# Attention and MLP in one kernel: two maxima tiles of each pair as 64-row products around the tails' products with v, and an early load of the fourth pair's X

**Profile.** The page is one execution under the profiler, slowest core; times in us unless marked ns, Lnnn a source line. Parts: engine busy times, 40 slices in busy tenths (PEclk is TensorE's granted clock), DMA queues, the critical chain, the costliest instruction groups (busy, mean ns, idle before and its releaser), DMA issues.

```text
span 488.6 us, 7547 instructions
## 1 busy us (share of the span) xinstructions
PE 479.5 (98%) x2499; PEld 402.5 (82%) x2499; DVE 362.6 (74%) x566; ACT 255.4 (52%) x383; POOL 179.0 (37%) x208
## 2 busy tenths in 40 slices
PE   7899999999999999999999999999999999999997
PEld 7677888888888888888888878888888888888885
DVE  6866877786787678677866446999998899888731
ACT  4666776777687777767777343133223222222221
POOL 6855164336435542643460012233343121122110
PEclk9999999999999999999999999999999999999999
DMA  8306454535454454545433112233333233322232
GB/s 282 95 15 171 129 166 99 171 133 162 120 147 147 117 175 125 170 99 162 138 94 97 26 46 34 48 67 85 82 70 79 36 68 68 81 55 59 61 73 89
DMA packets 101006, 50.57 MB, mean 104 GB/s; under 512 B 90280, under 2 KB 90280, under 8 KB 99048
## 3 DMA queue, kind: packets, MB, share of 16 engines
q1 hardware_dynamic: 100152, 50.00, 38.5%
q10 hardware_dynamic: 816, 0.10, 0.1%
HBM read 33.33 MB, written 4.79 MB: 78 GB/s over the span
## 4 chain that ended last, share of the span: by engine, by line
PE 92%; DMA 2%; DVE 2%; ACT 1%; POOL 1%; SPq 1%; issue 1%; POOLq 0%; DVEq 0%; ACTq 0%
PE ps L1017 24%; PE ps L1045 20%; PE ps L1031 20%; PE ps L984 17%; PE ps L955 8%; PE ps L999 4%; DMA X<-x_in 2%; POOL X L379 1%; DVE nm L735 1%; SPq L281 0%; ACT p_main L548 0%; DVE X L676 0%; DVE X L702 0%; ACT QK L504 0%; DVE X L681 0%
## 5 line engine op out<-in xcount | busy, mean ns | idle before, releaser
L735 DVE TENSOR_REDUCE nm<-ps 128x1 fp32r<-128x576 f32 x144 | 108.1, 755 | 56.8 <-PE ps L955 54.8
L1017 PE MATMUL ps<-p_main,V 128*128 128x288 f32 x512 | 145.4, 406 | 0.0
L548 ACT ACTIVATE p_main<-ps 128x576 f32<-128x576 f32 x128 | 83.2, 650 | 47.4 <-PE ps L984 45.8
L379 POOL TENSOR_TENSOR X<-X,rope 128x1152 f32<-128x1152 f32 x28 | 73.5, 2644 | 91.6 <-DVE w_lo L752 89.1
L1017 PEld LDWEIGHTS ps<-p_main,V 128*128 128x128 f32 x512 | 90.1, 190 | 13.7 <-ACT p_main L548 0.2
L984 PE MATMUL ps<-QK 128*128 128x288 f32 x320 | 95.8, 380 | 0.8 <-ACT p_main L548 0.5
L1031 PE MATMUL ps<-w_hi,KB 128*128 128x512 f32 x288 | 91.4, 390 | 0.0
L1045 PE MATMUL ps<-w_hi,QK 128*128 128x512 f32 x288 | 91.0, 389 | 0.0
L984 PEld LDWEIGHTS ps<-QK 128*128 128x128 f32 x320 | 57.6, 189 | 20.8 <-issue 5.7
L984 PE MATMUL ps<-KB 128*128 128x288 f32 x320 | 67.8, 293 | 0.0
L569 ACT ACTIVATE X<-ps,neg_max 128x1024 f32<-128x1024 f32 x18 | 20.1, 1119 | 83.1 <-DVE neg_max L773 83.1
(11 more groups left out here) (87 smaller groups left out, 574.6 us busy)
## 6 DMA issues: line engine op xcount, KB each, us to landing
X<-x_in SPq DMA_DIRECT2D x14, 1152.0 KB, 5.1
V<-oe SPq DMA_DIRECT2D x213, 32.0 KB, 1.9
V<-v_in SPq DMA_DIRECT2D x32, 160.0 KB, 2.8
out<-X SPq DMA_DIRECT2D x18, 256.0 KB, 2.3
w_raw<-w_in SPq DMA_DIRECT2D x16, 256.0 KB, 3.0
xT<-oe SPq DMA_DIRECT2D x16, 144.0 KB, 2.4
inv<-inv_rows SPq DMA_DIRECT2D x16, 144.0 KB, 3.0
xT<-oe SPq DMA_DIRECT2D x16, 128.0 KB, 2.3
```

Source lines behind the costliest of these rows:

```text
L379: nc.gpsimd.tensor_tensor(x, x, rope[:, :, :], ALU.mult).then_inc(done, 1)
L548: nc.scalar.activation(dst[:, :].rearrange("p (b c) -> p b c", b=2), score_ps[:, :, 0:HALF], ACT.Exp, scale=SCALE).then_inc(exp_done, 1)
L735: nc.vector.tensor_reduce(nm[g][:, at:at + 1], src[:, :, 0:HALF], AX_XY, ALU.max, negate=True)\
L1017: ins = nc.tensor.matmul(o_ps[a][:, half, 0:HALF], v, p[:, half * HALF:(half + 1) * HALF], start=(k == 0), stop=(k == 9))
```

**Starting point.**

| What | Before |
|---|---|
| Time, median of 3 runs | 489.78 us |
| Profiled execution: its time, its span | 490.39 us, 488.6 us |
| Busy: TensorE, VectorE, ScalarE, GpSimd | 98%, 74%, 52%, 37% |
| Granted TensorE clock, mean | 0.999 |
| Chain of waits that ended last, TensorE's share | 92% |
| Tails' products (L999), starts in two following pairs | 182.95 and 199.79 us |
| Products for maxima (L955), 128 x 288 | 260, 304 ns each |
| Tails' products with v (L999), eight of them | 1.24 us |
| Reductions (L735), 128 x 576 | 144, 755 ns each |
| Low part of the weights (L752), one | 0.75 us |
| X from HBM, 1,152 KB, to landing | 5.1 us |

**Reference program.**

```python
# q, k, v: (4, 8, 576, 64) float32
def attention(q, k, v):
    q, k = rotate(q), rotate(k)                     # x1 cos - x2 sin, x1 sin + x2 cos
    scores = matmul(q, k.T) / sqrt(64)
    scores = scores - max(scores, axis=-1)
    p = exp(scores)
    return matmul(p / (sum(p, axis=-1) + 1e-9), v)

x = attention(q, k, v)                              # as 2304 tokens x 512
h = x @ w_in                                        # 512 x 1024
solu = h * softmax(h)
ln = (solu - mean(solu)) / sqrt(var(solu) + 1e-6) * g_ln
out = ln @ w_out                                    # 1024 x 512
```

**Change tried.**

- The fourth pair's X goes to its own place in xT, with a load issued directly behind the third pair's. The later loads into the X buffers count one use less.
- From the fourth pair on (JOINT = 3), the maxima of the last main tile of a and of the last main tile of b are computed together: for each half of the keys, one product of 64 rows for a and one for b (high parts only), into two halves of the PSUM slot. One such couple stands before `weigh_tails`, one behind it; the other tiles move up, and step 6 has none.
- VectorE reduces each couple to two columns (`joint_max`), takes the minimum of the negated maxima, and turns it in a buffer of its own; two row transfers go out in `rows_of_both`.
- VectorE's order changes: `add` goes between the two reductions of step 5, `w_low` from step 2 to step 1, and for the third pair `low_keys` and `low_queries` one step later.

```diff
--- before.py
+++ after.py
@@ -9,6 +9,7 @@
 F32R = mybir.dt.float32r
...
 ACT = mybir.ActivationFunctionType
+AX_X = mybir.AxisListType.X
 AX_XY = mybir.AxisListType.XY
...
 P = 128
@@ -30,6 +31,9 @@
 LN_EPS = 1e-6
...
 STEPS = 9
+JOINT = 3
+
+JOINT_ORDER = (0, 1, 2, 4, 5, None, None, 6, 7)
 EARLY = 6
...
 TURN = 32
@@ -48,6 +52,7 @@
 FIRST_MAXIMA = [((), (), ()), ((), (), ()), ((), (), ()), ((), (), (0,)), ((1,), (), (2,)), ((3,), (), (4,)),
...
 SECOND_MAXIMA = [((), (), (0,)), ((), (1,), ())] + [((s,), (), ()) for s in range(2, STEPS)]
+JOINT_MAXIMA = [((s,), (), ()) for s in range(5)] + [((5,), (), (6,)), ((), (), ()), ((7,), (), ()), ((8,), (), ())]
 SPARE = 3
...
 TAIL_COLS = [MAIN, S]
@@ -78,8 +83,9 @@
         KB = [sb(f"KB{c}", [P, 2, WIDE], F32R) for c in range(2)]
...
         rope = sb("rope", [P, 2, S])
-        nm = [sb(f"nm{g}", [P, TURN], F32R) for g in range(2)]
-        nm_row = [sb(f"nm_row{g}", [P, TURN]) for g in range(2)]
+        nm = [sb(f"nm{g}", [P, TURN], F32R) for g in range(3)]
+        nm_row = [sb(f"nm_row{g}", [P, TURN]) for g in range(3)]
+        nm_half = [sb(f"nm_half{h}", [P, 2]) for h in range(2)]
         tail_k = sb("tail_k", [P, S], F32R)
...
         p_tail = sb("p_tail", [P, S])
@@ -101,6 +107,7 @@
         rope_set = sem("rope_set")
...
         x_third = sem("x_third")
+        x_fourth = sem("x_fourth")
         gain_loaded = sem("gain_loaded")
...
         rows_early = [sem(f"rows_early{c}") for c in range(2)]
@@ -123,7 +130,9 @@
         tails_set = sem("tails_set")
...
         max_taken = sem("max_taken")
-        turned = [sem(f"turned{g}") for g in range(2)]
+        turned = [sem(f"turned{g}") for g in range(3)]
+        joint_zero = sem("joint_zero")
+        halves_joined = sem("halves_joined")
         score_ready = sem("score_ready")
...
         pv_done = sem("pv_done")
@@ -183,7 +192,9 @@
...
-            return xT[:, PAIRS - 4:PAIRS, :] if m == 2 else X[m % 2][:, :, :]
+            if m in (2, 3):
+                return xT[:, PAIRS - 4 * (m - 1):PAIRS - 4 * (m - 2), :]
+            return X[m % 2][:, :, :]
...
@@ -220,7 +231,15 @@
...
                 return (), (), ()
-            return FIRST_MAXIMA[s] if n == 0 else SECOND_MAXIMA[s] if n == 1 else ((s,), (), ())
+            return FIRST_MAXIMA[s] if n == 0 else SECOND_MAXIMA[s] if n == 1 else JOINT_MAXIMA[s]
+
+        def tile_at(m, at):
+
+            return at if m < JOINT else JOINT_ORDER[at]
+
+        def tails_at(m):
+
+            return BOTH if m < JOINT else BOTH - 1
...
@@ -285,14 +304,20 @@
             def rows_of_a(m):
...
                 sp.wait_ge(turned[0], m)
-                for j in range(BOTH):
+                for j in range(BOTH if m < JOINT else BOTH - 1):
                     row_part(m, 0, D, main_col(0, j), j, 4, done)
...
+            def rows_of_both(m):
+
+                sp.wait_ge(turned[2], m - JOINT + 1)
+                row_part(m, 2, D, main_col(0, BOTH - 1), 0, 4, rows_early[m % 2])
+                row_part(m, 2, 0, main_col(1, BOTH - 1), 1, 4, rows_late[m % 2])
+
             def rows_of_b(m):
                 sp.wait_ge(turned[1], m + 1)
-                for j in range(BOTH):
+                for j in range(BOTH if m < JOINT else BOTH - 1):
                     row_part(m, 1, 0, main_col(1, j), j, 4, rows_late[m % 2])
...
             def sums(m):
@@ -329,6 +354,7 @@
             sp.dma_start(x_of(1), x_d[1, :, :, :]).then_inc(x_loaded[1], 16)
...
             sp.dma_start(x_of(2), x_d[2, :, :, :]).then_inc(x_third, 16)
+            sp.dma_start(x_of(3), x_d[3, :, :, :]).then_inc(x_fourth, 16)
             sp.wait_ge(kb_ones[0], 2)
...
             sp.dma_start(gain[:, :], gain_d).then_inc(gain_loaded, 16)
@@ -345,13 +371,13 @@
                     inverse_in(n - 2)
...
                     rows_of_a(n + 1)
-                if n == 0:
-                    rows_of_b(1)
-                if n + 3 < PAIRS:
+                if 1 <= n < PAIRS - 3:
                     load_x(n + 3)
+                if JOINT <= n + 1 < PAIRS:
+                    rows_of_both(n + 1)
                 if 1 <= n < PAIRS - 1:
                     inverse_out(n - 1)
-                if 1 <= n < PAIRS - 1:
+                if n + 1 < PAIRS:
                     rows_of_b(n + 1)
...
             sums(PAIRS - 1)
@@ -392,7 +418,7 @@
...
                 if m >= 2:
-                    pool.wait_ge(max_ready, STEPS * (m - 1) + BOTH + 1)
+                    pool.wait_ge(max_ready, STEPS * (m - 1) + tails_at(m - 1) + 1)
                     pool.wait_ge(tails_set, 3 * m - 3)
...
                 pool.wait_ge(tails_set, 3 * m - 2)
@@ -481,7 +507,10 @@
                 if n + 2 < PAIRS:
...
                     pool.wait_ge(w_lo_done, n - 1)
-                    pool.wait_ge(x_loaded[n % 2], uses(n + 2) * 16 - (0 if n % 2 else 32))
+                    if n == 1:
+                        pool.wait_ge(x_fourth, 16)
+                    else:
+                        pool.wait_ge(x_loaded[n % 2], uses(n + 2) * 16 - (16 if n % 2 else 32))
                     rotate(n + 2)
...
                 if n >= 2:
@@ -721,9 +750,31 @@
                                         QK[c][own(a), 0, at:at + S].bitcast(F32), ALU.subtract)\
...
-            def row_max(m, i):
-                k, g = STEPS * m + i, int(i > BOTH)
+            def joint_max(m, k):
+
+                second = k % STEPS == BOTH + 2
+                nc.vector.tensor_reduce(nm_half[int(second)][:, :], max_slot(k)[0][:, :, 0:HALF], AX_X, ALU.max, negate=True)\
+                  .then_inc(max_taken, 1)
+                if second:
+                    dve.wait_ge(max_taken, k + 1)
+                    if m == JOINT:
+                        dve.wait_ge(joint_zero, 1)
+                    else:
+                        dve.wait_ge(turned[2], m - JOINT)
+                        dve.wait_ge(rows_early[(m - 1) % 2], early(m - 1))
+                        dve.wait_ge(rows_late[(m - 1) % 2], uses(m - 1) * LATE * 16)
+                    nc.vector.tensor_tensor(nm[2][:, 0:2], nm_half[0][:, :], nm_half[1][:, :], ALU.min)\
+                      .then_inc(halves_joined, 1)
+                    dve.wait_ge(halves_joined, m - JOINT + 1)
+                    nc.vector.transpose(nm_row[2][:, :], nm[2][:, :].bitcast(F32)).then_inc(turned[2], 1)
+
+            def row_max(m, place):
+                k, i = STEPS * m + place, tile_at(m, place)
                 dve.wait_ge(max_ready, k + 1)
+                if i is None:
+                    joint_max(m, k)
+                    return
+                g = int(i > BOTH)
                 if i == 0 and m == 1:
...
                 if i == 0 and m >= 2:
@@ -734,7 +785,7 @@
                 at = i - g * (BOTH + 1)
...
                   .then_inc(max_taken, 1)
-                if (i == BOTH and m >= 1) or i == STEPS - 1:
+                if (i == BOTH and m >= 1) or place == STEPS - 1:
                     dve.wait_ge(max_taken, k + 1)
...
                         dve.wait_ge(rows_early[(m - 1) % 2], early(m - 1))
@@ -852,18 +903,20 @@
                     for place in range(3):
...
                             row_max(n + 1, i)
+                        if place == 0 and s == 5 and n + 2 < PAIRS:
+                            add(n + 2)
                     if n == 1 and s == 0:
                         low_queries(2, 0)
-                    if s == 0:
+                    if s == (1 if n == 1 else 0):
                         low_keys(n + 1, 1)
-                    if s == 1:
+                    if s == (2 if n == 1 else 1):
                         low_queries(n + 1, 1)
-                    if s == 2 and n >= 2:
+                    if s == 1 and n >= 2:
                         w_low(n - 2)
-                    if s == 5 and n + 2 < PAIRS:
-                        add(n + 2)
                     if s == 6:
                         invert(n - 1)
+                    if s == 8 and n == 1:
+                        nc.vector.memset(nm[2][:, :].bitcast(F32), 0.0).then_inc(joint_zero, 1)
                     if s == 7 and n + 2 < PAIRS:
...
                     if s == 8 and n + 2 < PAIRS:
@@ -928,8 +981,17 @@
                 nc.tensor.matmul(to, nm[0][:, j:j + 1], ident_r[:, :], start=True, stop=True)\
...
-            def row_scores(m, i):
-                c, k = m % 2, STEPS * m + i
+            def joint_scores(m, k):
+
+                c, half = m % 2, k % STEPS - BOTH - 1
+                for a in range(2):
+                    at, keys = main_col(a, BOTH - 1), COLS[a] + half * HALF
+                    ins = nc.tensor.matmul(max_slot(k)[0][:, a, 0:HALF], QK[c][own(a), 0, at:at + P],
+                                           QK[c][own(a), 1, keys:keys + HALF], start=True, stop=True)
+                ins.then_inc(max_ready, 1)
+
+            def row_scores(m, place):
+                c, k, i = m % 2, STEPS * m + place, tile_at(m, place)
                 if i == 0:
...
                     pe.wait_ge(low_k_done[0], m + 1)
```

(3 more changed lines are left out.)

**Outcome.** New time over old: 1.0213, so slower.

The changed kernel takes 500.49 us (median of 4 runs, 499.19 to 501.59) for 489.77 us before: 10.7 us slower, a ratio of 1.0213 with an interval of 1.0196 to 1.0230. The forecast was 487.2 us.

The account below looks back on a forecast made before the run. TensorE was taken to bound the steady pairs. From 489.8 us, 1.4 us over 13 pairs (about 0.1 us each) and 1.2 us at the start were subtracted, giving 487.2 us, 8 times in 10 between 485.4 and 489.3 us.

Parts of the forecast that it names:

- The low part of the weights on VectorE: Steady pairs: moved ahead of a reduction, its 0.75 us ends that reduction about 0.53 us later; TensorE waits about 0.1 us.
- The step without a maxima tile: Step behind the tails: 1.37 us without its maxima, but 1.53 us seen in the last pair, with 0.23 us waiting for ScalarE.
- the 0.26 us: Gross gain per steady pair if the new couples overlap, 3.4 us over 13 pairs; about 0.2 us expected to stay.
- The step with the 64-row products: Around the tails' products with v: two new couples, row halves side by side, cost about 0.26 us together.
- The start: First pairs: early X load and moved low parts remove most of TensorE's 0.69 and 0.58 us waits; 1.2 us counted.
- the longer run of loads at the start: Kernel start: the longer load burst may delay the first pair's rows a little; no separate size given.

**Why the prediction was wrong.**

The forecast was 487.2 us; it came out at 500.49 us, and the side was wrong.

**The main cause: the row transfers of the joint tiles stand behind 1,152 KB of X and hold up the next pair's first scores.** The forecast summed what TensorE, ScalarE and VectorE would gain or lose and left out the way of the maxima's rows into KB altogether, so it counted nothing for it; that is the step that failed. The joint tiles bring together the last main tile of head a, whose maxima the next pair's first step needs, and that of head b, which has until its fifth step, and they are finished only in the last third of a pair. Their turned rows are issued 1.5 us behind the load of X and land 0.2 us after it, 4.16 us from issue to landing, where TensorE was ready 2.9 us after the issue (in the pair read here, the issue was at 191.27 us, and the weight load at 195.47 us had waited 1.34 us). Over the kernel that makes 11.9 us of waits, in exactly the 11 pairs that have both joint tiles and a load of X. With the two issues exchanged and nothing else, the kernel took 490.67 us, a ratio of 1.0008 for 1.0213: about 10 us of the loss, and the interval between pairs fell from a mean of 17.80 us to 17.00 us. With the order kept and only half of X's bytes, it took 491.61 us.

The trace fits the Trainium skill here: DMA: Bandwidth & Descriptors, section Queues, rings and completion order, says that each DMA engine takes up the descriptors of one ring in order. The numbers beside it are these: rows issued at 191.27 us landed at 195.43 us, just behind X's 195.25 us.

**The low part of the weights on VectorE: right in kind, too small.** This operation (0.75 us) was moved ahead of a reduction, and the forecast had it delay that reduction by 0.53 us and TensorE by 0.1 us a pair. TensorE waited 0.23 us. The step with that wait grew from 1.77 us to 2.03 us, and a pair from 16.81 us to 17.00 us; with the operation back in its old step, on top of the exchanged issues, the kernel fell from 490.67 to 488.34 us. So the term is 0.19 us a pair and, by the ratios, 2.2 us in all, where 0.1 us a pair and so 1.3 us were counted.

**The step without a maxima tile: right.** It was to take 1.53 us, held up for 0.23 us by ScalarE's exponential; it took 1.54 us and waited 0.23 us. The step after it was shorter by 0.09 us too. The forecast let about 0.2 us of the 0.26 us stay; 0.17 us did.

**The step with the 64-row products: 0.14 us too dear, and that eats the gain.** The forecast let the two couples cost 0.26 us together, no more than the one tile that had stood there. Compared are here the kernel with the start's changes alone and the one that has the joint tiles too, with their rows ahead of X and the low part in its old step. The first couple was cheap: from the score to the first weight load of the tails' products it took 0.96 us (179.82 to 180.78 us) in place of 1.13 us for a whole tile. But from there on to the next score it took 1.48 us in place of 1.17 us, 0.31 us for the second couple. So the two cost 0.26 - 0.17 + 0.31 = 0.40 us, an estimate that takes the tile at the forecast's 0.26 us, where 0.26 us had been counted for them. With 0.17 us gained in the two steps behind and 0.14 us lost here, 0.03 us a pair is left, and the kernel with both faults mended (488.34 us) is no faster beyond the intervals than the one without joint tiles (488.68 us).

By the traces it is not the shared PSUM slot that makes the second couple dear. Its weight load sat idle 0.33 us until VectorE had reduced the first couple, but the tails' products filled that time: from their first load to the next one it is 1.15 us with the wait and 1.17 us in the kernel without couples. By estimate from the starts of the products the wait cost 0.04 us. Behind the second couple the next score's load starts 0.33 us later. Two 64-row products on different row halves did run together (0.40 us for the two records, each 0.40 us), but the next product started 0.24 us behind the first couple and 0.34 us behind the second, where the forecast's sum needs 0.13 us for each. Why, no run here shows: a kernel with a second slot, or with both couples on one side of the tails' products, was not tried.

The Trainium skill, TensorEngine Tiling (Array Packing), Key Properties, says that a change of the tiling mode drains TensorE. The traces are in keeping with it, though they don't show the drain itself: with the start alone the weight loads sat idle 0.16 us ahead of the tails' 64-row products and 0.39 us ahead of the 128-row scores behind them. With couples on both sides the 0.16 us stands ahead of the first couple, and the tails' loads follow it with no idle time.

**The start: right in kind, 0.4 us too small.** The forecast gave 1.2 us to the early load of the fourth pair's X and the third pair's later low parts. Alone they brought the kernel to 488.68 us for 490.28 us, 1.6 us, and the longer run of loads at the start, which the forecast thought might delay the first pair's rows, gave back nothing of it. The two parts were not run apart.

The sum, by ratios times 490 us: start -1.6, joint tiles -0.2, the weights' low part +2.2, the rows behind X +10.0, together +10.4 us; the medians differ by 10.7 us.

**What to carry to other kernels.**

When work on a saturated engine is moved later, follow its results to the last reader, through reductions, turns and transfers, and look at what is issued on the same queue just ahead of them: here a 0.5 KB transfer issued 1.5 us behind a load of 1,152 KB landed 0.2 us after it, 4.16 us from its issue. Put urgent small transfers ahead of prefetches; exchanging two statements gave back 10 us. And don't take the idle time of weight loads for a price before you have looked at what the products did meanwhile: a wait of 0.33 us for a PSUM slot cost about 0.04 us by estimate, since TensorE still had products to run.

**What the runs showed that was not expected.**

A wait of the weight load is not lost in full. The 11 waits on the rows add up to 11.9 us, but the kernel gained only about 10 us by their going; TensorE's own products waited 6.7 us in 9 of them by the view of waits. The 13 waits for the shared PSUM slot, 4.4 us of weight loads in all, are in no line of the products' waits.

Two 64-row products on different row halves (L989) were recorded together in 0.40 us, where two 128-row products of the same 288 columns that start after a stop took 0.54 us and in a stream 0.43 us. These records overlap with the next products, though, so their lengths aren't prices: by the steps, the two couples cost 0.14 us more than the one 128-row tile that they replaced there.
